# Zero-padded gate weights: 64 moving columns in place of 8 and 16 for the second layer's gate products

## The edit

The gate weights of the second layer (8 columns, and the pair of 8 for the last 64 rows) now stand in the middle of a wider buffer of zeros: 64 moving columns are read at an offset that puts the 8 (or 16) gate columns at their place of the 64 output columns, and all twelve products of an expert accumulate into the same 64 columns. The buffer lies in `y_lo`, which is first written in the expert passes. Four small VectorE memsets at the start are new. The number of products and their stationary operands stay the same.

```diff
--- before.py
+++ after.py
@@ -73,9 +73,12 @@
         MARKS = 4
         rows_4 = sb("rows_4", [P, P, MARKS], F16)
         token_val = sb("token_val", [P, 2 * TP], F16)
-        gate_w = [sb("gate_w1", [P, GW]), sb("gate_w2", [P, E])]
-
-        gate_w_b = [sb("gate_w1_b", [P, 2, GW]), sb("gate_w2_b", [P, 2, E])]
+        WIDE = FC * E
+        y_lo = sb("y_lo", [P, SUB, DE])
+        gate_w2_wide, gate_w2_b_wide = y_lo[:, 0, 0:2 * WIDE - E], y_lo[:, 1, 0:2 * WIDE - 2 * E]
+        gate_w = [sb("gate_w1", [P, GW]), gate_w2_wide[:, WIDE - E:WIDE]]
+
+        gate_w_b = [sb("gate_w1_b", [P, 2, GW]), gate_w2_b_wide[:, WIDE - 2 * E:WIDE].rearrange("p (a e) -> p a e", a=2)]
 
 
         x_pad = sb("x_pad", [P, (PAD + TP) * D])
@@ -151,7 +154,6 @@
         xb_lo = sb("xb_lo", [P, T], F32R)
         h_hi = sb("h_hi", [P, FC, T], F32R)
         h_lo = sb("h_lo", [P, FC, T], F32R)
-        y_lo = sb("y_lo", [P, SUB, DE])
         y = sb("y", [P, SUB, DE])
         rows_f, token_f = y[:, 0, 0:P], y[:, 1, 0:2 * TP]
 
@@ -279,7 +281,7 @@
         y_scattered = sem("y_scattered")
 
         LAYER_W = [(w1_1, w2_1), (w1_2, w2_2)]
-        N_CONST = 12
+        N_CONST = 16
         WARM = 14
         SUBS16 = 16 * SUB
         LISTS_BY_POOL = 3
@@ -1335,6 +1337,9 @@
             for w in gate_w_b:
                 nc.vector.memset(w[0:DR, 1, :], 0.0).then_inc(consts_made, 1)
                 nc.vector.memset(w[DR:P, 0, :], 0.0).then_inc(consts_made, 1)
+            for wide_w, n in ((gate_w2_wide, E), (gate_w2_b_wide, 2 * E)):
+                nc.vector.memset(wide_w[:, 0:WIDE - n], 0.0).then_inc(consts_made, 1)
+                nc.vector.memset(wide_w[:, WIDE:2 * WIDE - n], 0.0).then_inc(consts_made, 1)
             dve.wait_ge(consts_made, N_CONST)
             nc.vector.tensor_copy(rows_4[:, :, :], rows_f.unsqueeze(2).broadcast_to([P, P, MARKS]))
             nc.vector.tensor_copy(token_val[0:DR, :], token_f[0:DR, :])
@@ -1901,10 +1906,12 @@
                 pe.wait_ge(w2_turned_in, e + 1)
                 a0, a1, b = w2_turned[e]
                 for i in range(FC // 2):
-                    nc.tensor.matmul(ps_gates[e][:, 2 * i:2 * i + 2, :], b[:, i * P:(i + 1) * P], gate_w_b[1][:, :, :], start=True, stop=False)
+                    pair_at = WIDE - 2 * E - 2 * i * E
+                    nc.tensor.matmul(ps_gates[e], b[:, i * P:(i + 1) * P], gate_w2_b_wide[:, pair_at:pair_at + WIDE], start=(i == 0), stop=False)
                     for f in (2 * i, 2 * i + 1):
-                        last = nc.tensor.matmul(ps_gates[e][:, f, :], (a0, a1)[f // 4][:, f % 4 * P:(f % 4 + 1) * P], gate_w[1][:, :],
-                                                start=False, stop=(f % 2 == 1))
+                        at = WIDE - E - f * E
+                        last = nc.tensor.matmul(ps_gates[e], (a0, a1)[f // 4][:, f % 4 * P:(f % 4 + 1) * P], gate_w2_wide[:, at:at + WIDE],
+                                                start=False, stop=(f == FC - 1))
                 last.then_inc(gates_ps, 1)
 
             def keep_clock():
```

## The computation

```python
x = attn_out.reshape(B * S, D)                 # 7168 tokens, 192 wide
# layer 1: two of eight experts per token
logits = x @ w_gate
noisy_logits = logits + np.log1p(np.exp(x @ w_noise)) * noise
top2 = np.argpartition(-noisy_logits, 2, axis=1)[:, :2]
...
h = np.maximum(x[mask] @ w1[e], 0.0)           # w1[e]: 192 x 1024
out[mask] += top2_w[mask, k, None] * (h @ w2[e])   # w2[e]: 1024 x 192
...
# layer 2: one of eight
logits = x @ w_gate2
expert_idx = np.argmax(logits, axis=1)
...
ye = np.maximum(xe @ w1[e], 0.0) @ w2[e]
out[mask] = gate_w[mask, None] * ye
```

## The kernel as it stood

| | before |
|---|---|
| median of 3 runs (lowest to highest) | 1124.25 us (1118.5 to 1124.39) |
| profiled execution, its own time / its span | 1128.06 us / 1126.3 us |
| mean granted TensorE clock | 0.969 |
| busy: PE, VectorE, ScalarE, GpSimd | 1057.9, 792.0, 562.2, 477.9 us |

### Profiler output for the unedited kernel

How to read it: one execution, slowest core, us unless ns; L and a number is a source line. 1 busy time by engine, 2 the same in 40 slices (tenths; PEclk the granted TensorE clock), 3 DMA queues, 4 the chain that set the end, 5 groups by cost and what they waited for, 6 DMA issues and landing times.

```text
span 1126.3 us, 30026 instructions
## 1 busy us (share of the span) xinstructions
PE 1057.9 (94%) x7694; PEld 986.5 (88%) x7695; DVE 792.0 (70%) x1433; ACT 562.2 (50%) x1199; POOL 477.9 (42%) x515
## 2 busy tenths in 40 slices
PE   3999799999999999999999999999689889999996
PEld 2779699898999999999999989999579778999996
DVE  8995999999678755455666776555578975665663
ACT  2334255455454345435665544444675545555652
POOL 1000245556445344444454444445344545444551
PEclk9996699999999999999999999999899898999999
DMA  8437433333323323354564333424885634543420
GB/s 258 128 92 231 105 95 115 113 97 111 107 83 93 89 79 115 95 159 149 171 187 127 100 90 92 115 83 123 288 226 163 177 100 128 151 130 105 112 79 17
DMA packets 103578, 143.02 MB, mean 127 GB/s; under 512 B 27245, under 2 KB 81853, under 8 KB 103276
## 3 DMA queue, kind: packets, MB, share of 16 engines
q1 hardware_dynamic: 84700, 99.74, 30.3%
q0 software_dynamic: 18832, 42.74, 13.0%
HBM read 110.74 MB, written 34.40 MB: 129 GB/s over the span
## 4 chain that ended last, share of the span: by engine, by line
PE 75%; DVE 9%; issue 6%; DMA 4%; ACT 2%; DVEq 1%; POOL 1%; ACTq 0%; SPq 0%; POOLq 0%
PE ps_y L2066 19%; PE ps_y L2072 10%; PE ps_h L2003 7%; PE ps_h L2007 6%; PE ps_h L2004 6%; PE ps_h L2010 6%; PE ps_h L1991 4%; PE ps_h L1823 3%; PE ps_y L2093 2%; PE ps_x L1980 2%; PE ps_x L1981 2%; DVE h_lo L1164 1%; DMA out_dram<-y,write_now 1%; DMA row<-in_moe_w_dram 1%; PE ps_y L2099 1%
## 5 line engine op out<-in xcount | busy, mean ns | idle before, releaser
L2066 PE MATMUL ps_y<-w_hl,h_hi 128*128 128x400 f32 (+1 forms) x1296 | 359.5, 361 | 1.1 <-ACT h_hi L1633 0.9
L1164 DVE SCALAR_TENSOR_TENSOR h_lo<-ps_h,h_hi 128x512 fp32r<-128x512 f32 x392 | 250.7, 684 | 149.7 <-ACT h_hi L1633 142.0
L1633 ACT ACTIVATE h_hi<-ps_h 128x512 fp32r<-128x512 f32 x358 | 196.1, 595 | 213.6 <-PE ps_h L1991 139.9
L2072 PE MATMUL ps_y<-w_hl,h_lo 128*128 128x200 f32 (+1 forms) x1296 | 284.6, 260 | 2.4 <-DVE h_lo L1164 2.4
L2066 PEld LDWEIGHTS ps_y<-w_hl,h_hi 128*128 128x128 f32 x1296 | 236.9, 189 | 1.9 <-ACT h_hi L1633 1.4
L2072 PEld LDWEIGHTS ps_y<-w_hl,h_lo 128*128 128x128 f32 x1296 | 228.3, 192 | 4.6 <-DVE h_lo L1164 4.5
L622 POOL DMA_INDIRECT row<-x_rows,read_now x126 | 142.2, 1129 | 186.2 <-issue 121.6
L2003 PE MATMUL ps_h<-xa_hi,w1a_hi 128*128 128x256 f32 x648 | 197.1, 304 | 6.3 <-issue 4.2
L2007 PE MATMUL ps_h<-xa_lo,w1a_hi 128*128 128x256 f32 x648 | 184.9, 285 | 0.7 <-DVE xa_lo L1143 0.6
L2004 PE MATMUL ps_h<-xa_hi,w1a_lo 128*128 128x256 f32 x648 | 183.5, 283 | 0.0
L2010 PE MATMUL ps_h<-xb_hh,w1b_hl 128*128 128x256 f32 x648 | 182.5, 282 | 0.0
(11 more groups left out here) (266 smaller groups left out, 1689.6 us busy)
## 6 DMA issues: line engine op xcount, KB each, us to landing
w_raw<-in_moe_w_dram SPq DMA_DIRECT2D x32, 768.0 KB
w1a_raw<-in_moe_w_dram SPq DMA_DIRECT2D x32, 512.0 KB, 3.5
w1b_raw<-in_moe_w_dram SPq DMA_DIRECT2D x64, 256.0 KB
x_pad<-in_x_dram SPq DMA_DIRECT2D x2, 2688.0 KB, 10.5
x_rows<-tok SPq DMA_DIRECT2D x7, 512.0 KB, 3.3
x_rows<-tok SPq DMA_DIRECT2D x14, 256.0 KB
scaled_rows<-tok SPq DMA_DIRECT2D x14, 256.0 KB, 3.1
scaled_rows<-tok SPq DMA_DIRECT2D x4, 896.0 KB, 7.6
```

Source lines behind the costliest of these rows:

```text
L1164: nc.vector.scalar_tensor_tensor(out=h_lo[:, i * GF:(i + 1) * GF, :], in0=ps_h[:, i, :].rearrange("p (f t) -> p f t", f=GF), scalar=0.0, i ...
L1633: act.activation(h_hi[:, i * GF:(i + 1) * GF, :], ps_h[:, i, :].rearrange("p (f t) -> p f t", f=GF), ACT.Relu).then_inc(h_hi_ready, 1)
L2066: nc.tensor.matmul(first, h_hi[:, i, cols], both_w, start=(i == 0), stop=False)
L2072: last = nc.tensor.matmul(second, h_lo[:, i, cols], high_w, start=False, stop=(i == FC - 1))
```

## A guess before measuring

TensorE at half clock was taken to bound the kernel ahead of the first pass; about 8 us from the late stretch and perhaps 2 from the early ones, less some tenths for memsets, made about -10 us: 1114 us, range 1107 to 1123.

## Timing with the edit

About level: a run takes 0.48% less time than it did.

The changed kernel takes 1116.78 us (median of 20 runs, 1112.78 to 1121.63) against 1121.84 us before (median of 20 runs, 1118.26 to 1128.23). The ratio is 0.9952, with a 95% interval of 0.9935 to 0.9969: 0.5% faster. The profiled executions were 1121.01 us (span 1119.3) against 1128.06 (span 1126.3), 7.0 us apart.

A forecast was written before the change was run, and what follows sets the result against it.

The forecast's parts named there:

- Wider products cost nothing: Gate products ahead of the first pass: 64 moving columns hide under the weight load as 128 do, at no cost.
- The clock holds: Ahead of the first pass: with TensorE seen streaming more, the clock's fall to 0.50 after the narrow products should not come.
- 8.4 us from the late stretch: From 94.3 us to the counts at 111.1: 16.8 us at half clock become 8.4 at full.
- about 2 from the early ones: Convolution passes behind the gates of experts 1 and 2: 2 x 1.6 us, of which VectorE lets through perhaps 2.
- The memsets cost some tenths: The four new memsets were to cost some tenths of a us.
- The passes behind keep the shift: Passes behind the preparation: bound by TensorE, they keep the whole gain, about 10 us, to the end.
- The second failed step: Ahead of the first pass: the profile's half clock from about 94.3 us to the counts was taken as the time to gain.

The follow-up runs named there:

- the first four experiments: Against the change: narrow products with its place and memsets, 1122.71 us; wide only for experts 3 to 7, 1118.89; only for 0 to 2, 1122.76; 32 columns, 1119.3.

## Review

### Why the prediction was right on the direction and gave twice the size

The forecast was 1114 us, 10 us below the 1124.25 of the first three runs; measured were 1116.78 us against 1121.84, a gain of 5.1 us (ratio 0.9952, 0.9935 to 0.9969). The time lies inside the range that was given, but the gain is half of the one forecast. That the forecast time is only 2.8 us too low is in part luck: the three runs it started from had a median 2.4 us above that of the twenty.

**The main cause of the gain is TensorE's granted clock ahead of the first pass.** The wide products keep it at full where the narrow ones let it fall. In the profiles the time at half clock ahead of the counts of tokens per expert falls from 23.9 us to nothing, the counts come 11.86 us sooner, and the first tile's transposes start at 122.89 us instead of 134.69. With the zeroed buffer and the memsets but the narrow products, it started at 134.67 us and the kernel took 1122.71 us. With wide products for experts 3 to 7 alone it started at 126.24, for experts 0 to 2 alone at 131.71, and in each the clock stayed at 1.00 where the products were wide and fell to 0.50 where they were narrow. Whether it is the columns streamed that hold the clock or the larger group of products that accumulate together, which grew along with them, no run separates.

**Wider products cost nothing: right.** Four passes with 64 moving columns take 0.45 us, four with 8 took 0.44, and eight transposes with 128 take 0.87. The weight load (PEld) was busy 4.00 of 4.00 us there, so a pass lasts as long as the load of its 128 stationary columns. The Trainium skill, "TensorE: Matmul & The Clock Gate", section on LDWEIGHTS, says that loading stationary columns takes their number over 1.2 GHz, whatever the rows, which gives an estimate of 0.107 us here. The trace agrees at full clock (0.11 us a pass); at half clock it has 0.21, and the measurement decides.

**The clock holds: right in the change's own profile, not in every position.** Up to the counts it never fell there. With the first loads 2 us later it fell once, at 69.1 us, in the last of expert 2's gate products. With 32 columns in place of 64 it held behind the convolution and fell at 49 and 69 us; that kernel took 1119.3 us.

**8.4 us from the late stretch (the gates of experts 3 to 5) and about 2 from the early ones (among the convolution): nearly right, the second too small.** The transposes ahead of the late stretch start at 83.03 us instead of 86.69, and VectorE is ready for the counts at 97.7 instead of 101.4, so the early stretches let through 3.6 us and not 2. The late stretch gave 8.2. The counts arrived at 99.95 us instead of 111.81.

**The memsets cost some tenths: wrong by a little.** None is to be seen: TensorE's first transposes start at 17.40 us instead of 17.36, and with the memsets but the narrow products the first tile was at 134.67 us against 134.69.

**"The passes behind keep the shift": this step failed.** In the first pair of profiles 11.8 us at the first tile became 7.0 at the end. TensorE bounds the passes, but its clock there is not fixed: in the change's profile it falls for 3.4 to 10.2 us at a time where the passes stall (at the first tile, near 210 and 254 us, and between 780 and 930 us; in the 4 us ahead of the six falls behind the first tile TensorE was busy 1.25 to 2.71 us). Not every such stall brings a fall: the kernel before was as idle from 261 to 265 us (busy 2.73 of 4 us) and kept its clock. The change's profile had 34.1 us at half clock in the passes, the one before 23.9, and the passes took 978.1 instead of 973.4 us. This is not the price of starting sooner: with twenty clock-keeping products instead of fourteen the first tile started at 123.42 us and the passes took 972.5 us, 20.5 of them at half clock. One part of the loss can be placed: the clock fell at 124.3 us, in the first tile, behind an idle gap of 1.05 us; with twenty products there was neither gap nor fall, and ScalarE's first copy of the hidden layer came 0.8 us sooner. That the gap makes the fall is not shown, as longer gaps in other profiles had none, and in the times of all runs twenty products show no gain over fourteen (averages of 1116.6 and 1117.0 us).

**The second failed step: one profile's half-clock stretches were taken for the kernel's.** The kernel before was profiled in a run at the top of its range (1128.06 us, of 1118.26 to 1128.23), and the change in one near the top of its own (1121.01 us, of 1112.78 to 1121.63). With only its loads held back 2 us, the clock of the kernel before came back in the midst of the narrow products, and the first tile came at 133.77 us, 0.9 sooner than without the delay. In that position the change brought the first tile 6.7 us sooner and the end 7.0 (medians 1125.24 and 1119.99 us). The Trainium skill, same page, section on the HAM clock gate, says that the window in which TensorE's activity is watched runs freely and does not reset when a kernel starts. The traces agree so far as that the same narrow products of expert 4, in the same order, ran at 0.44 us for four in the kernel with later loads and at 0.84 in the kernel before.

**What the average run shows.** The mean granted clock is on record for most timed runs. Of the kernel before, the 31 runs taken beside the first four experiments averaged 0.9730 and 1121.3 us; the change's 20 runs averaged 0.9793 and 1117.0. That is 60.5 and 46.2 us at half clock (twice the missing share, times the time), 14.3 us apart. Within the runs of either kernel 0.001 of clock, 2.24 us at half speed, goes with 0.73 us (before) and 0.87 us (change), 0.33 to 0.39 us for each. 14.3 us at that price are an estimate of 4.7 to 5.6 us, and the medians differ by 5.1. Another 24 runs of the kernel before, on another chip, averaged 0.9741 and 1120.4 us: 58.1 us at half clock, 11.9 from the change's, with 0.42 us for each, which makes 5.0. In the pair of profiles, the time before the first tile alone held 27.3 us less at half clock. Where the unprofiled runs have their stretches was not observed, so how much of the smaller average gain lies ahead of the first tile and how much in the passes stays open.

### What to carry to other kernels

When TensorE runs a stretch of small products back to back and the granted clock falls to 0.50, look at what they stream, and not only at whether the engine is busy: it was busy 4.00 of 4.00 us with 8 and 16 columns and ran at half speed. Here columns of zeros that hid under the weight load, with the products accumulating into one group, kept the clock at no cost that shows. Count the gain over several positions of the clock's stretches, though: one pair of profiles showed 11.8 us at the first tile where the medians keep 5.1, so set the forecast by the mean clock and time of many runs where they are to be had.

### What the runs showed that was not expected

- The price of half clock differs by place: where TensorE is the only bound it is nearly the full half (the late stretch, 17.1 us, gave 8.2 us back), over the expert passes 0.14 to 0.32 us for each us, without and with the one profile that lies apart, and over whole runs of the kernel before and the change 0.33 to 0.42.
- Two kernels that differed in place and memsets alone fell to half clock within 0.1 us of each other up to 793.9 us, and then not: at 831.4 us only one of them fell.
- An idle gap of 1.05 us between the clock-keeping products and the first tile came with half clock for 3.4 us in that tile, and so did gaps of 0.65, 0.90 and 1.12 us in three other kernels; gaps of 1.21, 1.47 (twice) and 1.70 us did not. The gap's length alone does not tell.
